# Weight-slot splits six steps ahead of use, slot sums on GpSimd and the last transform's additions on VectorE

## The edit

Three things move. (1) `split_step(n)`: for the slots after supertile 0, ScalarE makes the high part at step 2n - 7 instead of 2n - 5 and VectorE the low part at 2n - 6 instead of 2n - 4 (the slot is used at steps 2n and 2n + 1); the store of such a slot moves along by one slot. (2) The two slot sums of supertile 6 go from VectorE to GpSimd, at step 2n - 8. (3) The twelve additions of the last batch's transform go from GpSimd to VectorE, ahead of supertile 0, with `fix_row` behind them; on GpSimd the additions of the batch before now stand between its first and second `raw`.

```diff
--- before.py
+++ after.py
@@ -145,6 +145,11 @@
 
 
 RAW_SLOTS = [n for n in range(NSLOT * NG) if raw_slot(n)]
+
+
+def split_step(n):
+
+    return max(0, 2 * n - (4 if n < NSLOT else 6))
 
 
 
@@ -706,8 +711,9 @@
                     n = NSLOT * g + j
                     if n == 0:
                         store_w(1)
-                    if n + 2 in RAW_SLOTS and stored_slot(n + 2):
-                        store_w(n + 2)
+                    m = n + (2 if n + 2 < NSLOT else 3)
+                    if m in RAW_SLOTS and stored_slot(m):
+                        store_w(m)
                     if n + RING < NSLOT * NG:
                         load_w(n + RING)
             store_out(NG - 1, "22")
@@ -1406,7 +1412,7 @@
                     if (g, t - 8) in JOB_AT:
                         split_job_hi(JOB_AT[g, t - 8])
                     for n in RAW_SLOTS:
-                        if n > 1 and NSTEP * g + t == max(0, 2 * n - 5):
+                        if n > 1 and NSTEP * g + t == max(0, split_step(n) - 1):
                             split_slot_hi(n)
 
         @block.vector
@@ -1702,10 +1708,25 @@
 
             lo_up(0, 0)
             lo_up(0, 1)
+            def add_transform(b, t):
+
+                dve.wait_ge(ds_ready, NT * b + t + 1)
+                x = x_sb[b % 3]
+                prim, mirr = x[:, 2 * t, :], x[:, 2 * t + 1, :]
+                diff, summ = ds_sb[:, t, 0, :], ds_sb[:, t, 1, :]
+                nc.vector.tensor_tensor(prim[:, 0:LC], prim[:, 0:LC], diff, ALU.add)
+                nc.vector.tensor_tensor(prim[:, LC:D], prim[:, LC:D], summ[:, 255:0:-1], ALU.add)
+                nc.vector.tensor_tensor(mirr[:, 0:LC], mirr[:, 0:LC], summ, ALU.add)
+                last = nc.vector.tensor_tensor(mirr[:, LC:D], mirr[:, LC:D], diff[:, 255:0:-1], ALU.add)
+                last.then_inc(u_added, 1)
+
             for t in range(NT):
                 unfold(B - 1, t, False)
                 if t == 0:
                     split_slot_lo(1)
+            for t in range(NT):
+                add_transform(B - 1, t)
+            fix_row(B - 1)
 
             for g in range(NG):
                 more = g < NG - 1
@@ -1741,8 +1762,6 @@
                         lo_up(g + 1, 0)
                     if more and t == 55:
                         lo_up(g + 1, 1)
-                    if g == 0 and t == 2:
-                        fix_row(B - 1)
                     if g == 0 and t == 36:
                         nc.vector.memset(up_raw[:, :, 1, :], 0.0).then_inc(up_zeroed, 1)
                     if g == 0 and t == 43:
@@ -1788,9 +1807,9 @@
                     if (g, t - 9) in JOB_AT:
                         split_job_lo(JOB_AT[g, t - 9])
                     for n in RAW_SLOTS:
-                        if n > 1 and NSTEP * g + t == max(0, 2 * n - 4):
+                        if n > 1 and NSTEP * g + t == split_step(n):
                             split_slot_lo(n)
-                        if n > 1 and NSTEP * g + t == max(0, 2 * n - 6) and summed_slot(n):
+                        if 1 < n < NSLOT and NSTEP * g + t == max(0, split_step(n) - 2) and summed_slot(n):
                             sum_slot(n)
             read(NG - 1, "d6", 0)
 
@@ -1844,12 +1863,10 @@
                 for t in range(NT if b < B - 1 else 1):
                     add_transform(b - 1, t)
             raw(0, 0)
+            add_transform(B - 2, 1)
+            add_transform(B - 2, 2)
             raw(0, 2)
             raw(0, 3)
-            add_transform(B - 2, 1)
-            add_transform(B - 2, 2)
-            for t in range(NT):
-                add_transform(B - 1, t)
 
             for g in range(NG):
                 more = g < NG - 1
@@ -1864,6 +1881,9 @@
                         raw(g + 1, 2)
                     if more and t == 55:
                         raw(g + 1, 3)
+                    for n in RAW_SLOTS:
+                        if n > NSLOT and NSTEP * g + t == split_step(n) - 2 and summed_slot(n):
+                            sum_slot(n)
 
 
 def token_order():
```

## What the kernel has to compute

```python
kv = einsum('bhsd,bhse->bhde', k, v); o = einsum('bhsd,bhde->bhse', q, kv)     # B=8, H=8, S=576, 64
x = o / sqrt(mean(o * o, -1) + 1e-6) * g_norm           # -> rows [8, 576, 512]
u = x + real(fft(fft(x, axis=1), axis=2))
un = (u - mean(u)) / sqrt(var(u) + 1e-6)                # over the 512 features
x2 = u + relu(un @ w_ch1) @ w_ch2                       # first MLP, 512 -> 2048 -> 512
v = x2 + (U @ V applied over the sequence)              # rank 32
out = v + relu(v @ w2_ch1) @ w2_ch2                     # second MLP
```

## The kernel as it stood

| | before |
|---|---|
| device time, median of 3 | 1768.35 us (1768.2 to 1769.52) |
| profiled execution: time / span | 1766.42 us / 1764.5 us |
| TensorE busy | 1700.9 us (96%) |
| VectorE busy | 1374.1 us (78%) |
| ScalarE busy | 804.7 us (46%) |
| GpSimd busy | 238.4 us (14%) |
| granted TensorE clock, mean | 0.997 |

### Its profile

How to read it: one execution, slowest core, us unless ns; L and a number is a source line. 1 busy time by engine, 2 the same in 40 slices (tenths; PEclk the granted TensorE clock), 3 DMA queues, 4 the chain that set the end, 5 groups by cost and what they waited for, 6 DMA issues and landing times.

```text
span 1764.5 us, 27424 instructions
## 1 busy us (share of the span) xinstructions
PE 1700.9 (96%) x10712; PEld 1644.6 (93%) x10712; DVE 1374.1 (78%) x1724; ACT 804.7 (46%) x1169; POOL 238.4 (14%) x181
## 2 busy tenths in 40 slices
PE   6999889999999999999999999999999999999999
PEld 5877788889999998999999999999999999999999
DVE  4899868988888888887986867956957758658567
ACT  2443555544445445445454436435434444344343
POOL 0474270020010020020020010110100100100200
PEclk9999999999999999999999999999999999999999
DMA  7777559998898898988987777966867867767663
GB/s 236 246 247 224 212 165 383 369 363 289 303 343 282 324 325 285 326 310 304 327 292 253 279 240 242 358 224 240 273 227 249 282 219 254 262 224 253 235 244 126
DMA packets 124321, 478.15 MB, mean 271 GB/s; under 512 B 13089, under 2 KB 47201, under 8 KB 83618
## 3 DMA queue, kind: packets, MB, share of 16 engines
q1 hardware_dynamic: 121762, 475.22, 77.3%
q10 hardware_dynamic: 2432, 1.18, 0.2%
HBM read 396.14 MB, written 78.64 MB: 269 GB/s over the span
## 4 chain that ended last, share of the span: by engine, by line
PE 72%; DVE 17%; issue 4%; SPq 2%; POOL 2%; DMA 2%; ACT 1%; DVEq 0%; ACTq 0%; POOLq 0%
PE pair L952 11%; PE pair L954 11%; PE pair L953 11%; PE pair L983 6%; PE pair L985 6%; PE pair L984 6%; PE pair L972 5%; PE pair L974 5%; PE pair L975 5%; DVE t_lo L1604 3%; DVE t_raw L1623 1%; DVE w_sb L1532 1%; PE tr_ps L840 1%; PE pair L730 1%; DVE w_raw L1527 1%
## 5 line engine op out<-in xcount | busy, mean ns | idle before, releaser
L952 PE MATMUL pair<-t_hi,w_sb 128*128 128x384 f32 x1344 | 461.8, 344 | 20.5 <-DVE h_sb L1630 10.4
L953 PE MATMUL pair<-t_lo,w_sb 128*128 128x384 f32 x1344 | 455.8, 339 | 0.0
L954 PE MATMUL pair<-t_hi,w_sb 128*128 128x384 f32 x1344 | 455.5, 339 | 0.0
L1285 ACT ACTIVATE t_hi<-t_raw 128x768 fp32r<-128x768 f32 x240 | 203.0, 847 | 280.5 <-DVE t_raw L1623 280.4
L1604 DVE TENSOR_TENSOR t_lo<-t_raw,t_hi 128x768 fp32r<-128x768 f32 x300 | 303.3, 1019 | 25.7 <-ACT t_hi L1273 24.3
L1837 POOL TENSOR_TENSOR t_raw<-a_sb 128x768 f32<-128x768 f32 x60 | 129.7, 2163 | 1293.1 <-PE pair L975 568.1
L972 PE MATMUL pair<-w_sb,t_hi 128*128 128x256 f32 x1008 | 285.7, 283 | 8.5 <-DVE t_lo L1604 7.9
L974 PE MATMUL pair<-w_sb,t_hi 128*128 128x256 f32 x1008 | 282.9, 281 | 0.0
L975 PE MATMUL pair<-w_sb,t_lo 128*128 128x256 f32 x1008 | 282.8, 281 | 0.0
L952 PEld LDWEIGHTS pair<-t_hi,w_sb 128*128 128x128 f32 x1344 | 252.8, 188 | 31.0 <-issue 26.0
L953 PEld LDWEIGHTS pair<-t_lo,w_sb 128*128 128x128 f32 x1344 | 253.0, 188 | 2.4
(11 more groups left out here) (183 smaller groups left out, 2254.8 us busy)
## 6 DMA issues: line engine op xcount, KB each, us to landing
w_sb<-wc SPq DMA_DIRECT2D x263, 1024.0 KB, 5.7
wc<-w_sb SPq DMA_DIRECT2D x25, 1024.0 KB, 6.9
w_raw<-wr1a SPq DMA_DIRECT2D x24, 512.0 KB, 6.8
w_raw<-wr1b SPq DMA_DIRECT2D x24, 512.0 KB, 4.4
w_raw<-wr2a SPq DMA_DIRECT2D x10, 1024.0 KB, 8.4
wc<-pb_v SPq DMA_DIRECT2D x16, 640.0 KB, 5.7
u_dram<-x_sb SPq DMA_DIRECT2D x24, 384.0 KB, 5.8
res_sb<-u_dram SPq DMA_DIRECT2D x36, 256.0 KB, 7.6
```

The source lines that it names most:

```text
L952: nc.tensor.matmul(ps, w_hi, hi[:, x, :], start=(fresh and x == 0), stop=False, skip_group_check=True)
L953: nc.tensor.matmul(ps, w_hi, lo[:, x, :], start=False, stop=False, skip_group_check=True)
L954: last = nc.tensor.matmul(ps, w_lo, hi[:, x, :], start=False, stop=(x == 1), skip_group_check=True)
L1285: nc.scalar.activation(t_hi[r][:, :, :], t_raw[r][:, :, :], ACT.Copy).then_inc(hi_ready, 1)
```

## A guess before measuring

TensorE is busy 96% of the span, so gains come only from the roughly 60 us in which it waits. 1768.35 - 2.5 (start) - 4.5 (supertiles 1 to 4) = 1761.3 us; predicted 1761.5 us, between 1756 and 1768 us.

## Measured

Run time went down by 0.72%.

The changed kernel takes 1755.55 us (median of 10 runs) against 1768.3 us before: ratio 0.9928, 95% interval 0.9913 to 0.9943. That is 12.7 us, or 10 to 15 us by the interval; about 6.8 us were forecast. The profiled execution has a span of 1753.6 us against 1764.5.

A forecast was written before the change was run, and what follows sets the result against it.

The forecast's parts named there:

- the start of the first MLP: Start of the MLP: last batch's additions moved to VectorE store u some 10 us earlier; 2.5 us off net.
- one split of a weight slot in each of supertiles 1 to 4: Supertiles 1 to 4: a 1.13 us split in the chain into TensorE's waits falls into slack; 4.5 us off.
- The reason given first: Start of the MLP: VectorE's wait for the load of in_sb, 2.60 us after u's store, goes.
- the forecast 5: Start of the MLP: price of the additions on VectorE, 6 x 0.69 = 4.1 us, say 5 us with waits.
- The other reason given: Start of the MLP: transform halves awaited by TensorE's second step come earlier, as GpSimd adds the batch before first; no separate size.
- later supertiles show almost no waits: Supertiles after 4: almost no waits shown, so no gain was counted there.
- the two sums on GpSimd bring nothing to be seen: Later supertiles: moving the two sums to GpSimd brings nothing that can be seen.
- The strongest way to a slower kernel: Supertile 0: additions delay VectorE by their full 5 us, earlier splits only displace waits; 1773 us; chance of slower 0.06.

## Looking back

### Why the prediction was too small

It held that the kernel becomes faster for two reasons, the start of the first MLP and one split of a weight slot in each of supertiles 1 to 4, and both are found in the measurement. The time, 1755.55 us, lies 0.45 us below the range of 1756 to 1768, and the gain, 12.7 us, is 1.9 times the forecast 6.8. In the traces supertiles 1 to 4 gave 8.85 us where 4.5 were forecast, the start 4.0 where 2.5 were, supertile 6 1.1 where nothing was, and supertile 5 took 3.0 back.

**The main cause: one split of a weight slot left the chain of VectorE in supertiles 1 to 4, and a collision left with it.** With only that split moved, the one at step 8 of each later supertile, the kernel took 1760.32 us against 1769.02. The supertiles 1 to 4 together shortened by 8.3 us with it alone and by 8.85 us with the whole change.

**The step that failed is the size of this term.** The prediction took one split of 1.13 us off each of four chains, 4.5 us. Each chain lost 2.17 us, and the four supertiles took 8.85 us less in the traces. The price of the split was right; what it missed is the residual addition a few rows further down the same chain. It took 1.70 us before, although it adds 128x512 elements, as other rows do in 0.69 us. VectorE ran so late against TensorE that GpSimd's second raw (an addition that makes `t_raw`), which TensorE's progress releases, started in front of it, at 404.33 us against 405.00. With VectorE a split earlier, the addition is under way before GpSimd starts (399.90 us against 400.36), so it keeps its 0.69 us and the raw is held up instead (3.31 us instead of 1.84); of VectorE's work only a later split, for which nobody waits, is then stretched (1.99 us instead of 1.22). Shown by a kernel that is the one before but for GpSimd's raw held back in those supertiles: the addition took 0.68 us, the periods shortened by 1.1 us, and the kernel took 1764.52 us against 1769.02. The two halves, 1.1 us for the split and 1.0 us for the collision, make the 2.17 but for some hundredths.

The evidence was in the trace of before: TensorE's two waits in each of these supertiles sum to 2.1 us (8.7 us in nine waits), so about 2.1 us a supertile were on offer, and 1.13 were claimed. All but 0.2 us of each 2.1 went. A long row for a small operation inside the chain was the hint at the rest. The periods shortened by 2.1, 1.7, 2.5 and 2.5 us: in supertile 2 another wait of 0.8 us came up, and traces of one program differ by up to 0.4 us in a supertile.

**The last batch's additions on VectorE: right in direction, somewhat small.** Forecast were 2.5 us net; the traces show 4.3 us (this part alone) and 4.8 us (the whole change) from the last attention matmul to supertile 1, the timed runs of this part alone 2.9 us (ratio 0.9985, 0.9967 to 1.0003). The reason given first, the wait for in_sb, was right: 2.0 us of idle VectorE gone, and another 1.7 us because the first raw of supertile 0 no longer queues behind GpSimd's additions. The twelve additions and the row fix cost VectorE about 5 us, from 239.13 to 244.13, close to the forecast 5, and hid in its idle time as expected. The other reason given, that TensorE's second step would not wait for the transform's halves, hardly came true: that wait went from 1.4 to 1.1 us. It was 2.7 us in a kernel with the additions on VectorE but GpSimd's old order, so the new order is needed to keep it from growing. On VectorE the split of slot 1 stood between the first half and the rest and took 3.71 us instead of 1.21, while GpSimd made two raws.

**Supertile 6: forecast as nothing, measured as 1.1 us.** The prediction said that later supertiles show almost no waits and that the two sums on GpSimd bring nothing to be seen. The trace of before had waits of TensorE for VectorE there, 3.1 us in all (total, times, longest, from 1027 us to the end):

```profile
PE pair L952 <- DVE h_sb L1641: 2.1, 1, 2.1
PE pair L983 <- DVE t_lo L1604: 1.0, 2, 0.7
```

Supertile 6 lasts 129.43 instead of 130.57 us. The gain falls into its last 37 us (37.61 to 36.47), where VectorE is busy 34.9 us and has hardly a pause. The two sums, 1.21 us each, stood long before that, at 1072 and 1078 us, and VectorE's rows keep their distance from the supertile's start until 93.66 us, both with the sums and without, since where the first sum stood, right ahead of the reads that TensorE waits for, there is now a moved split of the same length. What left the last stretch is a split of 1.22 us (w_sb, at 1120.70 us before): with each split some 5 us earlier, one of them falls into a pause of VectorE of 1.16 us, and the run behind the pause holds one less. The sums have a part in it all the same: with the splits moved and the sums left on VectorE, TensorE's wait of 2.1 us became 3.3 and the supertile took 130.55 us, so the gain of the split was lost again. What the sums alone would bring was not run. GpSimd takes 2.40 us for one. The Trainium skill (GPSIMD Engine Reference, 4.1 Engine selection) puts elementwise work with two inputs at about twice VectorE's time on GpSimd, and these rows agree; it did not matter, as GpSimd had the time.

**Not forecast: supertile 5 gave back 3.0 us in the profiled execution.** TensorE waited 1.7 us there for the low half of x2, against 0.3 before, and right behind it the granted clock fell for some 3.4 us to the lower of its two levels, 1.2 GHz; TensorE's busy time in the supertile is 128.61 instead of 127.08 us, 1.5 us more for the same work. The two make 2.9 of the 3.0 us. Windows of the kernel after, before and in the fall of the clock:

```profile
890.00:894.00 4.00, 2.07 (x10) 1.29 (x9) 4.00 (x6) 2.37 (x4) 0.39 (x1) 1.00 0.43 126
894.00:898.00 4.00, 4.00 (x16) 4.00 (x15) 2.47 (x3) 1.45 (x3) 0.00 (x0) 0.57 0.72 239
```

I suspected the split that the change puts at the start of the supertile, behind a memset which waits for a store. With it put back the supertile took 130.48 us, so it is not the cause. The longer wait is not shown to come from the change: the memset's wait varied from 2.9 to 4.9 us over the eight traces, and three kernels with the old program in this supertile showed 1.4, 1.6 and 2.4 us of TensorE's wait here. The fall of the clock came in this supertile in all three kernels with all later splits moved and in none of the five others, which is one trace each; whether it goes with the change stays open.

The strongest way to a slower kernel that was named, additions that cost their full 5 us in the full stretch from 292 us on, did not happen: that stretch has the same length (29.89 of 30 and 52.93 of 53 us busy) and only starts 4 us earlier.

### What to carry to other kernels

Size a gain by the wait of the engine which sets the time, not only by the duration of the instruction that you move. The wait says how much is on offer (8.7 us of waits here, 8.85 us gained), and if the instruction is shorter, look in the chain for a second row that will change with it. A row that is much longer than others of its shape is a hint at a collision, and an engine that is late against another can be late enough to meet it. Where all engines run in order, moving a piece that nobody awaits yet by two steps can be worth nearly twice its own length (2.17 us for 1.13 here). And place a gain before you name its cause: in supertile 6 two sums of 1.21 us went and 1.1 us was gained, but not where the sums had stood.

### What the runs showed of the hardware

GpSimd and VectorE stretch each other, and which of them pays depends on the order in which they come. An addition of two SBUF tiles on VectorE took 1.70 instead of 0.68 us when a GpSimd addition had started 0.67 us ahead of it; a split took 3.71 instead of 1.21 us beside an addition and two raws of GpSimd; and GpSimd's raw of 1.84 us was stretched to 3.31 us where VectorE was at work first. The timeline of GpSimd in the kernel after:

```profile
400.36 3.31 POOL L1856 TENSOR_TENSOR t_raw<-a_sb 128x768 f32<-128x768 f32 x1 [16.02 <-PE pair L960]
```

It came 0.23 us before the end of VectorE's residual addition (399.90 us, 0.69). VectorE then ran the split of pb_v at 400.50 us in 1.49 us, as fast as without GpSimd, and the raw ended 1.7 us behind that split. The Trainium skill (SBUF — State Buffer, "SBUF: two separate sides") describes the pair of ports as an exclusive lock for a whole instruction rather than a shared bandwidth. The trace agrees in kind. In one case the one that came second is delayed by about what is left of the other's instruction (404.33 + 1.83 - 405.00 = 1.16 us, and the addition was 1.02 us longer). But the delay can cover more than that one instruction. The raw at 400.36 us waited for the addition and also for the split behind it. The split of 3.71 us (234.17 us, kernel after) came 0.15 us before the end of a GpSimd addition and was delayed by 2.5 us: GpSimd's next addition (234.28 us, 0.72) and the first of its two raws (from 234.97 us) went first. A raw that started at 245.43 us, while VectorE had its instructions without a pause, took 5.34 us.

The granted clock can fall behind a short wait of TensorE, but does not always. Behind the 1.7 us in supertile 5 it fell in the whole change and in the kernel with one split put back, and behind 1.4 us there in the kernel with the splits alone moved; behind 2.4 us at the same place, in the kernel with only the last batch's additions moved, it stayed at 1.00, and so it did behind 1.6 and 1.4 us in two others. In supertile 3 TensorE waits 1.9 us at one place in all eight kernels; the clock fell behind it in four of them and not in the other four, the kernels before and after among them. In supertile 6, behind 2.1 us, it fell in three of eight. Each fall lasted about 3.4 us, and TensorE was busy 1.1 to 1.5 us longer in that supertile than in kernels with the same program there whose clock stayed.
